# Cosine and sine parts of a Fourier stage combined in PSUM with tables of twice the width, in a Fourier transform with two expert layers

**Profile.** One profiled execution on the slowest core, in us unless ns is written; L12 is line 12 of the kernel. 1 busy time (PEld: TensorE's weight loads), 2 busy tenths in 40 slices (PEclk: granted clock), 3 DMA queues, 4 the chain that ended last, 5 costly groups with the idle time before them and its releaser, 6 DMA issues. The chain is left out here.

```text
span 3021.4 us, 79534 instructions
## 1 busy us (share of the span) xinstructions
PE 2589.2 (86%) x21948; PEld 2221.9 (74%) x21949; DVE 1741.3 (58%) x5634; ACT 1136.3 (38%) x2740; POOL 770.3 (25%) x747
## 2 busy tenths in 40 slices
PE   6665640999999999989899992999999999999997
PEld 3444430888878787878777881888888888888887
DVE  6776752677777777777777782333333333333332
ACT  2344441444444444444444441333333333333332
POOL 0456465122222222222222222111111111111111
PEclk9787765999999999999999995999999999999999
DMA  7657465222222222222222125111111111111110
GB/s 266 250 187 248 150 241 229 72 72 72 74 70 73 69 76 65 72 71 72 70 72 69 58 85 227 50 48 46 47 49 45 49 47 49 46 49 49 49 46 17
DMA packets 100747, 279.06 MB, mean 92 GB/s; under 512 B 18558, under 2 KB 36746, under 8 KB 90769
## 3 DMA queue, kind: packets, MB, share of 16 engines
q1 hardware_dynamic: 69920, 195.53, 19.5%
q0 software_dynamic: 30576, 80.17, 7.3%
HBM read 161.16 MB, written 118.28 MB: 92 GB/s over the span
## 5 line engine op out<-in xcount | busy, mean ns | idle before, releaser
L1311 PE MATMUL m_h_ps<-m_xT,wall 128*128 128x256 f16 x9888 | 1136.3, 276 | 58.6 <-issue 55.3
L1335 PE MATMUL m_y_ps<-wall,m_h 128*128 x9888 | 1135.2, 275 | 31.3 <-ACT m_h L1397 16.0
L1311 PEld LDWEIGHTS m_h_ps<-m_xT,wall 128*128 x9888 | 974.0, 99 | 191.2 <-issue 68.8
L1335 PEld LDWEIGHTS m_y_ps<-wall,m_h 128*128 128x128 f16 x9888 | 960.6, 98 | 173.8 <-issue 43.5
L1397 ACT ACTIVATE m_h<-m_h_ps 128x512 f16<-128x512 f32 x824 | 473.0, 593 | 1325.1 <-PE m_h_ps L1311 1324.7
L1492 DVE SCALAR_TENSOR_TENSOR m_h<-m_h_ps,m_h 128x512 f16<-128x512 f32 x824 | 560.1, 690 | 430.4 <-ACT m_h L1397 413.3
L1663 POOL DMA_INDIRECT out<-m_xout,m_dest x206 | 200.3, 972 | 947.5 <-ACT m_xout L1405 914.1
L1663 POOL DMA_INDIRECT rows<-m_xout,m_dest x206 | 233.9, 1135 | 666.7 <-DVE m_xout L1577 633.4
L480 POOL DMA_INDIRECT rows<-rowbuf,dest x192 | 229.0, 1193 | 245.6 <-issue 133.6
L1405 ACT ACTIVATE m_xout<-m_y_ps,m_sc 128x256 f32<-128x256 f32 x412 | 172.4, 472 | 152.6 <-DVE m_sc L1529 141.5
L1294 PE MATMUL m_t_ps<-ident,m_xin 128*128 128x128 f32 x824 | 128.0, 278 | 118.8 <-DMA m_xin<-rows 118.8
(11 more groups left out here) (210 smaller groups left out, 1746.1 us busy)
## 6 DMA issues: line engine op xcount, KB each, us to landing
m_xin<-rows SPq DMA_DIRECT2D x206, 258.0 KB, 2.6
wall<-in_x_fold SPq DMA_DIRECT2D x16, 1536.0 KB, 7.3
wall<-w_parts SPq DMA_DIRECT2D x24, 1024.0 KB, 14.4
wall<-in_moe_w SPq DMA_DIRECT2D x32, 512.0 KB, 7.4
m_wf<-in_moe_w SPq DMA_DIRECT2D x32, 512.0 KB, 5.7
w_parts<-m_wparts SPq DMA_DIRECT2D x16, 1024.0 KB, 8.3
w_parts<-wall SPq DMA_DIRECT2D x8, 1056.0 KB, 10.7
wall<-w_parts SPq DMA_DIRECT2D x8, 1056.0 KB, 16.7
```

Of the source, the lines that this page charges most:

```text
L1311: last = t.matmul(h_ps[:, f // 2, f % 2, :], w[:, wp, c, f * P:(f + 1) * P], xT[:, par, xp, c, :], start=(n == 0), stop=(n == 3 * KC - 1))
L1335: last = t.matmul(y_ps[:, r, 0:cols], h[:, par, hp, f, r * P:(r + 1) * P], w[:, wp, f, 0:cols], start=(n == 0), stop=(n == 3 * FC - 1))
```

**Old kernel.**

| | before |
|---|---|
| median of 3 runs | 3022.35 us |
| profiled execution | 3023.24 us |
| span of its profile | 3021.4 us |
| PE / PEld busy | 2589.2 / 2221.9 us |
| DVE busy | 1741.3 us |
| ACT busy | 1136.3 us |
| POOL busy | 770.3 us |
| mean granted TensorE clock | 0.935 |

**Task.**

```python
X = np.fft.fft(x, axis=1)
X = np.fft.fft(X, axis=2)
x = X.real.reshape(B * S, D)
# layer 1: logits = x @ w_gate                     layer 2: logits = xn @ en.T / tau, rows and embeddings normalised
expert_idx = np.argmax(logits, axis=1)
probs = softmax(logits)                            # gate_w: the probability of the chosen expert
h = np.maximum(x[mask] @ w1[e], 0.0)               # 256 x 1024
out[mask] = gate_w[mask, None] * (h @ w2[e])       # 1024 x 256
```

**Modification.** The cosine table `dc` is now stored twice side by side and the sine table `ds_` as minus sine and plus sine, both 2 x 137 columns. For each tile of 128 frequencies two matmuls of 274 columns accumulate in one PSUM bank, and ScalarE copies the 274 columns with the bias straight to `ab` (`both_signs`). `combine` on VectorE and its buffer are gone, PE waits tile by tile instead of pair by pair, and the order in which ScalarE builds rows is changed; before `spectrum` overwrites its buffers VectorE waits for the tiles that read them. In the first expert layer the row scale comes from the row's sum of squares, which ScalarE takes from PSUM at the start of a step (`squares`), instead of from its largest value, which VectorE reduced. Scales of weights lose a reciprocal and a step.

```diff
-WSTEPS = 7
+WSTEPS = 5
...
-    c["c_dc"] = cos_d[:, :P + 1].astype(np.float32)
-    c["c_ds"] = sin_d[:, :P + 1].astype(np.float32)
+    c["c_dc"] = np.stack([cos_d[:, :P + 1]] * 2, axis=1).astype(np.float32)
+    c["c_ds"] = np.stack([-sin_d[:, :P + 1], sin_d[:, :P + 1]], axis=1).astype(np.float32)
...
+def scale_of_norm(ch, nc, s, total, top_exp, tmp):
+
+
+    field = (380 + 2 * top_exp) << 22
+    ch.step(nc.vector.tensor_scalar(tmp, total, SSTINY, None, ALU.max))
+    ch.step(nc.vector.tensor_scalar(s.bitcast(I32), tmp.bitcast(I32), 1, HALFEXP, ALU.logical_shift_right, ALU.bitwise_and))
+    ch.step(nc.vector.tensor_scalar(tmp.bitcast(I32), s.bitcast(I32), -1.0, float(field), ALU.mult, ALU.add))
+    ch.step(nc.vector.tensor_scalar(s.bitcast(I32), tmp.bitcast(I32), POW2, None, ALU.bitwise_and))
+
...
-    esb = sb("esb", [P, 2, CW])
...
-    dc = sb("dc", [P, CW])
-    ds_ = sb("ds", [P, CW])
+    dc = sb("dc", [P, 2, CW])
+    ds_ = sb("ds", [P, 2, CW])
...
+    d_out = d_ps[:, :, 0:2 * CW].rearrange("p r (s c) -> p r s c", s=2)
...
-            def even_part(b, i):
-
-                act.wait_ge(sm["d_done"], NC * b + i // 2 + 1)
-                for r in range(2):
-                    s.activation(esb[:, r, :], d_ps[:, r, 0:CW], ACT.Identity, bias=at(g0[:, i + r], b)).then_inc(sm["e_done"], 1)
+            def both_signs(b, par, i):
+
+                for t in (i, i + 1):
+                    act.wait_ge(sm["d_done"], NT * b + t + 1)
+                    s.activation(ab[:, par, t], d_out[:, t % 2], ACT.Identity,
+                                 bias=at(g0[:, t], b)).then_inc(sm["ab_done"], 1)
 
...
-                        even_part(b - 1, i)
+                        both_signs(b - 1, 1 - par, i)
 
                 even_n(b, 0)
-                rows_2(8)
                 before(6)
-                rows_2(9)
                 even_n(b, 1)
                 before(8)
+                rows_2(8)
+                rows_2(9)
+                before(10)
                 rows_2(10)
-                before(10)
                 rows_2(11)
                 w_squares(b, 0)
                 even_n(b, 2)
...
                     exps(b - 1)
                 else:
                     act.wait_ge(sm["init"], INIT_G0)
-                even_part(b, 0)
-                rows_1(0, 1)
+                both_signs(b, par, 0)
+                rows_1(0, 2)
                 even_n(b, 3)
-                even_part(b, 2)
+                both_signs(b, par, 2)
+                rows_1(2, 4)
                 w_hi(b, 0)
-                rows_1(1, 2)
-                even_part(b, 4)
-                rows_1(2, 6)
+                both_signs(b, par, 4)
                 w_hi(b, 1)
-                rows_1(6, 8)
+                rows_1(4, 8)
...
-                init.step(v.tensor_copy(dc[:, P + 1:CW], x_ps[:, 0, :]))
-                init.step(v.tensor_copy(ds_[:, P + 1:CW], x_ps[:, 1, :]))
+                for i in range(2):
+                    init.step(v.tensor_copy(dc[:, i, P + 1:CW], x_ps[:, 0, :]))
+                init.step(v.tensor_scalar(ds_[:, 0, P + 1:CW], x_ps[:, 1, :], -1.0, None, ALU.mult))
+                init.step(v.tensor_copy(ds_[:, 1, P + 1:CW], x_ps[:, 1, :]))
...
+                if later(b, 1):
+                    dve.wait_ge(sm["d_done"], NT * (b - 1) + (NC if cl < 2 else NT))
...
-                ch.step(v.reciprocal(s_, tmp))
-                ch.step(v.tensor_scalar(tmp.bitcast(I32), s_.bitcast(I32), 1, None, ALU.logical_shift_right))
-                ch.step(v.tensor_scalar(s_.bitcast(I32), tmp.bitcast(I32), HALFEXP, None, ALU.bitwise_and))
+                ch.step(v.tensor_scalar(s_.bitcast(I32), tmp.bitcast(I32), 1, HALFEXP, ALU.logical_shift_right, ALU.bitwise_and))
                 for q, top in ((0, W1EXP), (1, W2EXP)):
-                    v.tensor_scalar(tmp[:, q:q + 1].bitcast(I32), s_[:, q:q + 1].bitcast(I32),
-                                    float((127 << 22) + (top << 23)), None, ALU.add).then_inc(sm["dvW"], 1)
-                dve.wait_ge(sm["dvW"], WSTEPS * b + 6)
-                ch.n = 6
+                    v.tensor_scalar(tmp[:, q:q + 1].bitcast(I32), s_[:, q:q + 1].bitcast(I32), -1.0,
+                                    float((380 + 2 * top) << 22), ALU.mult, ALU.add).then_inc(sm["dvW"], 1)
+                ch.n = 4
+                dve.wait_ge(sm["dvW"], WSTEPS * b + ch.n)
...
-            def combine(b, par, t):
-
-
-                dve.wait_ge(sm["e_done"], NT * b + t + 2)
-                odd_part = d_ps[:, :, CW:2 * CW]
-                v.tensor_tensor(ab[:, par, t:t + 2, 0], esb[:], odd_part, ALU.subtract)
-                v.tensor_tensor(ab[:, par, t:t + 2, 1], esb[:], odd_part, ALU.add).then_inc(sm["ab_done"], 1)
...
-                if later(b, 2):
-                    dve.wait_ge(sm["row_built"], ROWSTEP * (b - 1))
-                now(0)
...
-                if later(b, 1) or i:
-                    pe.wait_ge(sm["ab_done"], NC * b + i // 2)
                 for r in range(2):
+                    if later(b, 1) or i:
+                        pe.wait_ge(sm["ab_done"], NT * b + i + r - 1)
                     cols = slice((c + r) * P, (c + r + 1) * P)
-                    t.matmul(d_ps[:, r, 0:CW], g[2 * q][:, cols], dc[:], start=True, stop=True)
-                    last = t.matmul(d_ps[:, r, CW:2 * CW], g[2 * q + 1][:, cols], ds_[:], start=True, stop=True)
-                last.then_inc(sm["d_done"], 1)
+                    t.matmul(d_ps[:, r, 0:2 * CW], g[2 * q][:, cols], dc[:].rearrange("p s c -> p (s c)"), start=True, stop=False)
+                    t.matmul(d_ps[:, r, 0:2 * CW], g[2 * q + 1][:, cols], ds_[:].rearrange("p s c -> p (s c)"), start=False,
+                             stop=True).then_inc(sm["d_done"], 1)
...
-                if first_layer:
-                    act.wait_ge(sm["rows_out"], 2 * b + 2)
-                    for r in range(2):
-                        s.activation(sq[:, r], xout[:, par, r, 0:D], ACT.Square, accum_out=sc[:, 5, r:r + 1]).then_inc(sm["sumsq"], 1)
+
+            def squares(b):
+
+
+                act.wait_ge(sm["y_done"], b + 1)
+                if later(b, 1):
+                    act.wait_ge(sm["root"], b)
+                    act.wait_ge(sm["scale"], b)
+                for r in range(2):
+                    s.activation(sq[:, r], y_ps[:, r, 0:D], ACT.Square, accum_out=sc[:, 5, r:r + 1]).then_inc(sm["sumsq"], 1)
 
             def exps(b):
                 act.wait_ge(sm["fac"], b + 1)
...
 
             def step(b, par, m, up=True, turn=True, ep=True):
 
+                if ep and first_layer:
+                    squares(b - 2)
...
+                dve.wait_ge(sm["sumsq"], 2 * b + 2)
...
-                ch.step(v.tensor_reduce(sc[:, 0, :], y_ps[:, :, 0:D], AX.X, ALU.max, apply_absolute_value=True))
                 ch.step(v.tensor_reduce(sc[:, 11, :], y_ps[:, :, D:W2C], AX.X, ALU.max))
                 ch.step(v.tensor_tensor(rt[:, 0], y_ps[:, :, D:W2C], sc[:, 11, :].unsqueeze(2).to_broadcast([P, 2, E]), ALU.subtract))
-
-                scale_pow2(ch, nc, sc[:, 3, :], sc[:, 0, :], XMAX, sc[:, 1, :])
+                scale_of_norm(ch, nc, sc[:, 3, :], sc[:, 5, :], XEXP, sc[:, 1, :])
...
-                ch.step(v.tensor_tensor(sc[:, 14, :], sc[:, 8, :], sc[:, 6, :], ALU.mult))
+                ch.step(v.tensor_tensor(sc[:, 14, :], sc[:, 7, :], sc[:, 6, :], ALU.mult))
```

More of the change, by code:

```diff
@@ L52 @@
 XMAX = 8.0
+XEXP = 7
 W1EXP = 8
@@ L66 @@
 RING = 8
-INIT_EMB, INIT_GATES, INIT_F0, INIT_F1, INIT_G0 = 17, 22, 26, 29, 30
+INIT_EMB, INIT_GATES, INIT_F0, INIT_F1, INIT_G0 = 17, 24, 28, 31, 32
 def constants():
@@ L337, in fft_phase @@
         "consts", "tabs0", "tabs1", "tabs2", "tabs3", "small_in", "bias_in", "zero_rows", "init", "initpe", "initact",
-        "initpool", "x_in0", "x_in1", "fold", "s_done", "ev_done", "g_done", "d_done", "e_done", "ab_done",
+        "initpool", "x_in0", "x_in1", "fold", "s_done", "ev_done", "g_done", "d_done", "ab_done",
         "w_in0", "w_in1", "w2t_in", "w_sumsq", "w_all", "corr", "w_scale", "w_hi", "w_lo", "w_out0", "w_out1",
@@ L398, in _ @@
                 sp.dma_start(t[:], a[n]).then_inc(sm["consts"], 16)
-            sp.dma_start(dc[:, 0:P + 1], a["c_dc"]).then_inc(sm["consts"], 16)
-            sp.dma_start(ds_[:, 0:P + 1], a["c_ds"]).then_inc(sm["consts"], 16)
+            sp.dma_start(dc[:, :, 0:P + 1], a["c_dc"]).then_inc(sm["consts"], 16)
+            sp.dma_start(ds_[:, :, 0:P + 1], a["c_ds"]).then_inc(sm["consts"], 16)
             sp.dma_start(kcm, a["c_kc"]).then_inc(sm["consts"], 16)
@@ L617, in _ @@
             for i in range(NC, NT, 2):
-                even_part(B - 1, i)
+                both_signs(B - 1, 1, i)
                 if i == NC:
@@ L845, in largest @@
             def largest(b, par):
-                dve.wait_ge(sm["ab_done"], NC * b + NC // 2)
+                dve.wait_ge(sm["ab_done"], NT * b + NC)
                 v.tensor_reduce(r24[:, 0, 0:NC], ab[:, par, 0:NC, :, 0:P + 1], AX.XY, ALU.max,
```

(28 more changed lines are left out.)

**Forecast.** VectorE was taken to set the Fourier stage's pace at 56 us a batch, with PE the bound after. 64 us there plus 3 us in the first expert layer made 3022 less 67, 2955 us; 8 in 10 between 2915 and 2998.

**Outcome.** Faster: a run takes 3.4% less time than it did.

With the change the kernel takes 2918.69 us (median of 4 runs, 2917.79 to 2921.9) against 3022.31 us before: a ratio of 0.9658, with an interval of 0.9642 to 0.9675, or 103.6 us less.

What follows compares the result with a forecast made beforehand.

Steps and rivals of the forecast that it cites:

- 64 were forecast: Fourier stage: 8 us gained a batch, 64 us in eight batches.
- 3 were forecast: First expert layer: 3 us of gain, as PE is busy 1112 of 1200 us there.
- handover at every pair of tiles: Fourier stage: PE to ScalarE to VectorE and back; without it VectorE loses 5.3 us work and 12 us waits a batch.
- The new bound: Fourier stage after the change: PE bounds at 47 to 50 us a batch, less if its clock rises.
- The term of 13 us a batch: PE, Fourier stage: 48 tile matmuls of 0.27 us double, adding 13 us to 33 us of work a batch.
- GpSimd's scatters: Fourier stage: 24 scatters of 1.2 us plus gaps take 37 to 45 us a batch, close behind PE.
- the dropped reduction: First expert layer: VectorE drops a reduction of 0.69 us as the squares replace it.
- the wait for the squares: First expert layer: VectorE waits about 1.2 us for ScalarE's squares, which move ahead of the row scales.
- ScalarE's wider eviction: Fourier stage: 256 columns in about 0.47 us against 0.37 for 137; at most 2 us a batch, off the path.
- The strongest way to be slower: VectorE's epilogue starts 0.5 us later in 103 blocks, costing 50 us; Fourier stage gains only 10: 3062 us. Slower: 0.05.

**Why the time fell inside the predicted range, and by other causes than predicted.**

The forecast was 2955 us within 2915 to 2998. The measured 2918.69 us lies near its lower end. Direction and range held; three of the steps behind them did not. That the time lies in the range is in part luck: the Fourier stage gained 76 us where 64 were forecast, but mostly by a cause that the forecast did not have, and the first expert layer gained 30 where 3 were forecast.

**The cause in the Fourier stage was named wrongly.** The prediction read PE's and VectorE's waits as the price of a handover at every pair of tiles (PE, ScalarE, VectorE, PE), which ends when VectorE no longer combines. The main cause of the measured outcome is ScalarE's order of work. Before, its row building for tile 8 stood ahead of the tile copies, and waited once a batch about 10 us for row buffers that the scatters still held; VectorE (9.13 us) and PE (14.26 us) waited behind it. The new row order alone, in the kernel before, moved the end of the stage from 450.6 to 392.4 us; the old order put back into the whole change moved it from 374.7 to 425.0 us. So the order is worth 50 to 58 of the 76 us (its two parts, the copies put ahead of that row building and the other rows built earlier, were always moved together), and all the rest of the Fourier part, the accumulation in PSUM with ScalarE evicting both above all, 18 to 26. With VectorE given additions of the size of the old combinations, which nobody waits for, the stage ended 21 us later than with the change. That is about all the rest, so little is left for the shorter handover itself. The Trainium skill, "PSUM — Partial Sum Buffer", section "Engine vs sequencer instructions", states that ScalarE's queue is strict FIFO. By that rule copies that are ready can't pass a row building that waits, and the trace agrees: they start 0.92 us behind the end of the 10.60 us of idle time.

The signs were in the waits before. PE's 84.3 us for VectorE came in 13 waits with a longest of 15.3 us, far more than a handover by two copies of 0.37 us and two combinations of 0.44 us can cost. The mean, 6.5 us, hid one wait of 14 us a batch. The wait of VectorE named ScalarE's copy, and one step further back ScalarE waited for the scatters, in the same view of waits from 131 to 431 us:

```profile
ACT rowbuf L518 <- DMA rows<-rowbuf,dest: 52.5, 5, 11.6
```

The prediction stopped one step short.

**The new bound was mis-sized.** PE with its doubled columns was to be the bound at 47 to 50 us a batch. A batch now takes 41.5 and 43.2 us (starts of the first spectrum matmuls of three batches: 146.58, 188.10 and 231.34 us), against 53.8 and 52.6 before (161.28, 215.07, 267.68), where the prediction reckoned with 56. With the sine matmul cut from 274 columns to 8 the stage ended only 4 us earlier, so the doubling is nearly free here. The term of 13 us a batch was priced at the low clock. With PE's long waits shorter (14.3 and 6.0 us a batch before, 9.0 us after) the granted clock from 75 to 350 us is 0.90 against 0.76, and the 384 spectrum matmuls, unchanged, cost 136.4 us of PE instead of 155.1. A tile matmul of double width costs 0.37 us and not 0.54, which makes 5 us a batch for 48 of them instead of 13.

What PE waits for now are the counts of VectorE's routing, 49.2 us in 230 us. One step back stands the same stall: ScalarE still waits 7 to 9.6 us a batch for row buffers, and the copies of the third pair, which the routing needs, stand behind it. GpSimd, which sends the scatters, is busy or between two of them in 212 of the 230 us. So the traces read as if GpSimd's scatters now set the pace, which the prediction had at 37 to 45 us a batch, close behind PE; no run shortened them, so this is not shown.

**The first expert layer gained 30 us and not 3.** The prediction weighed the dropped reduction against the wait for the squares, and called both small because PE was busy 1112 of 1200 us. The main cause of the 30 us is the reduction that fell away. It took 0.69 us a block and stood in VectorE's chain ahead of the count of routed rows. PE's sequencer waits for that count, and the load of the expert index for the next down matmuls stands behind it. Before, the count ended at a median of 4.83 us behind the start of up and the down matmuls started at 6.32 us; with the change it is 4.10 and 5.77 us. The gap between PE's transposes and the down matmuls, summed over the layer, fell from 26.3 to -5.0 us. In a kernel with the Fourier part of the change and the expert layer of before, shortening the reduction to 8 columns took the time from 2962.22 to 2930.37 us; with the reduction put back into the whole change it was 2969.55 us. The wait for the squares, put at 1.2 us a block, cost less than the reduction gave: VectorE stood idle 140 us in all ahead of its 103 epilogues after and 99 us before, 0.4 us a block more. The profile named ScalarE's and VectorE's hidden tiles (`m_h`) as what ended PE's wait, though the tiles of that block had long been written. It was the sequencer, which the idle time of a matmul group doesn't show.

**What held.** ScalarE's wider eviction costs little: 0.48 us for 274 columns against 0.37 for 137, and PE's wait for it ahead of the tiles is 7.1 us from 75 to 450 us. The strongest way to be slower, the later epilogue in 103 blocks, didn't occur: the count came earlier.

**What to carry to other kernels.**

Follow a wait back until an engine is reached that waits for nothing else in the cycle, and look at the longest single wait, not at the sum. Ahead of a widened or moved computation ask whether an instruction that may wait for a transfer stands in the same engine's order ahead of work that others need; moving it was here worth more than the new arithmetic. Then read the new trace the same way: here the same wait stands one step behind what holds PE now. For PE, count the register loads and semaphore waits of its sequencer as part of the chain: PE was 93% busy in the first expert layer, and half a microsecond more on VectorE ahead of those waits, once in each of 103 blocks, still cost 30 us.

**What the hardware showed.**

- An expert index load on PE's sequencer took 0.30 us at the median of 103 and at most 1.59 us before (1.43 us in one block whose down matmuls then started 1.48 us after the transposes had ended). In most blocks it begins 0.2 to 0.3 us after the count that the sequencer waits for, and where it is late the first matmul follows 0.66 to 0.7 us after its end. The Trainium skill, "DMA: Bandwidth & Descriptors", section "Latency and other measured facts", gives a floor of about 600 ns for such a load; here the median is half of that, and the measurement decides.
- At the same granted clock doubled columns cost double, and what they cost a stage hangs on the clock. From one tile matmul's start to the next (each has two records) it is 0.23 us before and 0.46 us after at 2.4 GHz, and 0.46 and 0.92 us at 1.2 GHz, which is granted behind waits of 14.26 and 9.45 us. All in all the cosine matmuls grew only from 47.9 to 64.4 us, as the granted clock rose from 0.76 to 0.90.
- A scatter of rows on GpSimd takes 0.97 us at the least and at the median and 2.5 us at most (120 to 350 us, after); between two of them lie 0.3 us.
- The time of the up matmuls behind the 16 turns of PE's loop in the first expert layer differs from kernel to kernel by up to 18 us in sum with the same code (30.0, 32.0 and 47.8 us above the usual). Of the 18 us, 15 are granted clock: the length of the stretches times the missing share of the clock sums to 22 and 37 us in the kernels with 30.0 and 47.8. No run here says why.
